# Attention ahead of two mixtures of experts: staggered slots on VectorE, GpSimd and ScalarE, later turning of probabilities, and two unread products ahead of each local turning

**Profiler page.** How to read it: one execution, slowest core, us unless ns; L and a number is a source line. 1 busy time by engine, 2 the same in 40 slices (tenths; PEclk the granted TensorE clock), 3 DMA queues, 4 the chain that set the end, 5 groups by cost and what they waited for, 6 DMA issues and landing times.

```text
span 812.5 us, 15472 instructions
## 1 busy us (share of the span) xinstructions
PE 745.4 (92%) x4867; PEld 613.7 (76%) x4868; DVE 492.9 (61%) x937; ACT 333.3 (41%) x430; POOL 195.6 (24%) x241
## 2 busy tenths in 40 slices
PE   2698889888999999999999988999999999999993
PEld 1477778678788887888877867678888888888883
DVE  4776776627966988879897876821426423455210
ACT  1244444434534644446452532022636535556221
POOL 4557373411011111111211100101112112221211
PEclk9998777967999999999999998989999999999997
DMA  9964312281861644537464430431345642561110
GB/s 260 267 181 113 106 59 80 91 326 43 320 262 41 213 174 142 179 118 228 161 238 152 150 130 13 162 99 53 140 141 173 209 142 72 207 209 73 39 39 17
DMA packets 46583, 118.26 MB, mean 146 GB/s; under 512 B 5943, under 2 KB 5943, under 8 KB 45840
## 3 DMA queue, kind: packets, MB, share of 16 engines
q1 hardware_dynamic: 35552, 88.32, 33.2%
q0 software_dynamic: 7200, 22.55, 8.0%
q10 hardware_dynamic: 3792, 6.87, 2.2%
HBM read 100.68 MB, written 18.09 MB: 146 GB/s over the span
## 4 chain that ended last, share of the span: by engine, by line
PE 61%; DVE 19%; issue 9%; ACT 3%; POOL 3%; DVEq 2%; DMA 1%; SPq 0%; POOLq 0%; ACTq 0%
PE psum L1150 15%; PE psum L1122 14%; PE psum L1128 8%; PE psum L1155 7%; PE psum L1137 3%; DVE w_lo L731 3%; DVE psum L889 2%; PE psum L1108 2%; PE psum L1053 2%; POOL prob L380 2%; PE psum L1046 2%; PE psum L1028 1%; DMA qT<-in_q_cols 1%; DVE l_now L889 1%; PE psum L1170 1%
## 5 line engine op out<-in xcount | busy, mean ns | idle before, releaser
L731 DVE TENSOR_TENSOR w_lo<-staged,w_hi 128x1024 f32 (+1 forms) x128 | 148.1, 1220 | 25.7 <-issue 23.0
L1150 PE MATMUL psum<-w_hi,hid_hi 128*128 128x512 f32 x352 | 141.7, 402 | 4.5 <-ACT hid_hi L592 2.9
L1122 PE MATMUL psum<-w_hi,x_hi 128*128 128x512 f32 x352 | 143.1, 407 | 1.6 <-ACT x_hi L571 1.6
L1122 PE MATMUL psum<-w_lo,x_hi 128*128 128x512 f32 x352 | 140.6, 399 | 0.0
L878 DVE TENSOR_TENSOR hid_lo<-psum,hid_hi 128x1024 fp32r<-128x1024 f32 x44 | 53.8, 1223 | 141.1 <-ACT hid_hi L592 141.1
L1150 PE MATMUL psum<-w_lo,hid_hi 128*128 128x512 f32 x352 | 137.9, 392 | 0.0
L542 ACT ACTIVATE w_hi<-staged 128x1024 f32 (+1 forms) x128 | 124.7, 1048 | 4.1 <-issue 3.7
L565 ACT ACTIVATE y_sb<-psum,gate_list 128x512 f32<-128x512 f32 x44 | 30.3, 689 | 203.6 <-PE psum L1155 200.6
L889 DVE CUSTOM_DVE_ANT_0 psum<-y_sb,wg 128x512 f32<-128x512 f32 x168 | 109.9, 728 | 0.0
L1128 PE MATMUL psum<-w_hi,x_lo 128*128 128x512 f32 x352 | 90.0, 398 | 3.4 <-DVE x_lo L872 3.4
L1155 PE MATMUL psum<-w_hi,hid_lo 128*128 128x512 f32 x352 | 87.1, 389 | 0.0
(11 more groups left out here) (170 smaller groups left out, 945.1 us busy)
## 6 DMA issues: line engine op xcount, KB each, us to landing
staged<-in_moe_w SPq DMA_DIRECT2D x128, 512.0 KB, 5.4
y_rows<-y_sb POOLq DMA_DIRECT2D x22, 256.0 KB, 4.7
v_win<-in_v_rows SPq DMA_DIRECT2D x36, 140.0 KB
staged<-in_v_rows SPq DMA_DIRECT2D x8, 576.0 KB
x_rows<-x_out ACTq DMA_DIRECT2D x18, 256.0 KB, 2.7
kT<-in_k_cols SPq DMA_DIRECT2D x3, 1164.0 KB, 13.8
qT<-in_q_cols SPq DMA_DIRECT2D x3, 1152.0 KB, 16.5
wg<-in_w_gate_t ACTq DMA_DIRECT2D x1, 2048.0 KB, 10.5
```

The costliest lines, as they stand in the source:

```text
L731: w.tensor_tensor(w_lo[:, at], staged[:, c * PIECE:(c + 1) * PIECE], w_hi[:, at].bitcast(F32), ALU.subtract).then_inc(lo_done[half], 1)
L1122: m.matmul(psum[:, c, :], x_hi[:, i, :], wt[:, o:o + 512], start=(i == 0 and wt is w_hi), stop=False)
L1150: m.matmul(psum[:, 5, :], hid_hi[:, i, :], wt[:, o:o + DM], start=(i == 0 and wt is w_hi), stop=False)
```

**Old kernel.**

- time, median of 3 runs: 808.87 us (806.44 to 815.7)
- the profiled execution: 814.17 us, its span 812.5 us
- PE busy: 745.4 us (92%)
- DVE busy: 492.9 us (61%)
- ACT busy: 333.3 us (41%)
- POOL busy: 195.6 us (24%)
- mean granted clock of PE: 0.942

**Computes.**

```python
# B, H, S, D = 4, 8, 576, 64; factor = 4
def sm_attn(qq, kk, vv):
    s = scale * np.matmul(qq, kk.transpose(0, 1, 3, 2))
    s = s - np.max(s, axis=-1, keepdims=True)
    a = np.exp(s)
    a = a / (np.sum(a, axis=-1, keepdims=True) + 1e-09)
    return np.matmul(a, vv)
q_d = q.reshape(B, H, Sd, factor, D).mean(axis=3)      # k_d, v_d likewise
out_up = np.repeat(sm_attn(q_d, k_d, v_d), factor, axis=2)
mask = np.abs(pos[:, None] - pos[None, :]) < factor
# out_local: the same softmax over all keys, with the scores outside mask at -1e9
attn_out = out_up + out_local

# N, D, E, F = 2304, 512, 8, 1024; layer 1 has an output gate as well, layer 2 has not
e_idx = np.argmax(x @ w_gate, axis=1)
out[mask] = gate_w[mask, None] * eom[mask, e, None] * (np.maximum(x[mask] @ w1[e], 0.0) @ w2[e])
```

**Change tried.** DVE, POOL and ACT are staggered: in slot k DVE takes the maxima of unit k and then the sums of unit k-1; POOL shifts unit k and normalises unit k-1; ACT takes the exponentials of unit k-1. PE turns unit k-3 (was k-2) and multiplies unit k-4 with v (was k-3), and the rings of probabilities, maxima and sums have four places instead of three. Ahead of each turning of a local unit, PE makes two products of 128x128 by 128x128 into a score bank that is free, and nobody reads them. The tables of DVE are made before the first unit instead of in slot 2, for which POOL counts first. The v rows of batch 0 are loaded behind its q and k, and added up by DVE in slot 2 instead of by POOL in slots 0 to 2.

```diff
+RING, TURN = 4, 3
-        for b, slots in enumerate(((0, 1, 2), (4, 5, 6), (11, 12, 13), (19, 20, 21))):
+        for b, slots in ((1, (4, 5, 6)), (2, (11, 12, 13)), (3, (19, 20, 21))):
...
             load_qk(0, slice(1, 2), qk_first[1])
-            load_v4(0)
             load_qk(0, slice(2, 3), qk_first[2])
             load_qk(0, slice(3, 4), qk_first[3])
+            load_v4(0)
...
             for slot in order.slots:
+                if slot == 2:
+                    load_v4(1)
+                    load_qk(2, slice(0, HP), qk_in[2])
...
 # POOL
             for k in order.slots:
                 if order.unit(k, "local"):
                     shift(k)
+                if order.unit(k - 1):
+                    normalise(k - 1)
                 if k in order.v_steps:
                     sum_v(*order.v_steps[k])
-                if order.unit(k):
-                    normalise(k)
...
 # ACT
             for k in order.slots:
-                if order.unit(k - 5, "local"):
-                    logits_out(order.units[k - 5][1])
-                if order.unit(k - 2):
-                    probs_out(k - 2)
-                if order.unit(k - 4, "local"):
-                    rows_out(order.units[k - 4][1])
-                if order.unit(k - 3, "pooled"):
-                    pooled_out(k - 3)
-                if order.unit(k):
-                    exps(k)
+                if order.unit(k - TURN - 3, "local"):
+                    logits_out(order.units[k - TURN - 3][1])
+                if order.unit(k - 1):
+                    exps(k - 1)
+                if order.unit(k - TURN):
+                    probs_out(k - TURN)
+                if order.unit(k - TURN - 2, "local"):
+                    rows_out(order.units[k - TURN - 2][1])
+                if order.unit(k - TURN - 1, "pooled"):
+                    pooled_out(k - TURN - 1)
...
 # DVE
+            def sum_first_v():
+                total = v_sum[:, 0, :, :]
+                dve.wait_ge(v4_in, 32)
+                chain.link(w.tensor_tensor(total, v4[:, :, 0, :], v4[:, :, 1, :], ALU.add))
+                chain.link(w.tensor_tensor(total, total, v4[:, :, 2, :], ALU.add))
+                w.tensor_tensor(total, total, v4[:, :, 3, :], ALU.add).then_inc(v_pooled, 1)
...
+            tables()
             pool_pair(0, 0)
             pool_pair(0, 1)
             for k in order.slots:
-                if k == 2:
-                    tables()
                 if order.unit(k):
                     maxima(k)
-                if order.unit(k - 3, "local"):
-                    add_pooled(k - 3)
-                if order.unit(k):
-                    sums(k)
+                if order.unit(k - 1):
+                    sums(k - 1)
+                if order.unit(k - TURN - 1, "local"):
+                    add_pooled(k - TURN - 1)
                 if order.unit(k + 2, "pooled"):
                     pool_pair(*order.units[k + 2][1:])
+                if k == 2:
+                    sum_first_v()
...
 # PE
-            def stay_busy(count):
+            def stay_busy(count, k=None):
+                if k:
+                    pe.wait_ge(s_read, min(k, order.n))
+                bank = 2 if k is None else 2 * ((k + 1) % 2)
                 for _ in range(count):
-                    m.matmul(psum[:, 2, 0:P], earlier[:, :], ones[:, :], start=True, stop=True)
+                    m.matmul(psum[:, bank, 0:P], earlier[:, :], ones[:, :], start=True, stop=True)
+            pe.wait_ge(tok_table, 11)
             for k in order.slots:
                 if order.unit(k):
                     scores(k)
-                if order.unit(k - 5, "local"):
-                    gate_logits(order.units[k - 5][1])
-                if order.unit(k - 2):
-                    turn_probs(k - 2)
-                if order.unit(k - 4, "local"):
-                    rows(order.units[k - 4][1], k - 4)
-                if order.unit(k - 3):
-                    times_v(k - 3)
+                if order.unit(k - TURN - 3, "local"):
+                    gate_logits(order.units[k - TURN - 3][1])
+                if order.unit(k - TURN, "local"):
+                    stay_busy(2, k)
+                if order.unit(k - TURN):
+                    turn_probs(k - TURN)
+                if order.unit(k - TURN - 2, "local"):
+                    rows(order.units[k - TURN - 2][1], k - TURN - 2)
+                if order.unit(k - TURN - 1):
+                    times_v(k - TURN - 1)
```

More of the change, by code:

```diff
@@ L72, in __init__ @@
         self.n = len(self.units)
-        self.slots = range(self.n + 5)
+        self.slots = range(self.n + TURN + 3)
         self.v_steps = {}
-        for b, slots in enumerate(((0, 1, 2), (4, 5, 6), (11, 12, 13), (19, 20, 21))):
+        for b, slots in ((1, (4, 5, 6)), (2, (11, 12, 13)), (3, (19, 20, 21))):
             for f, slot in enumerate(slots, 1):
@@ L156, in attention_moe @@
         k_pool = sb_early("k_pool", [P, HP, POOL_RING])
-        prob = [sb_early(f"prob{i}", [P, H, KS + 1]) for i in range(3)]
+        prob = [sb_early(f"prob{i}", [P, H, KS + 1]) for i in range(RING)]
         turned = [sb_early(f"turned{i}", [HALF, H * P]) for i in range(2)]
@@ L160, in attention_moe @@
         dprobT = [buf[:, 0:4 * SD].rearrange("p (s c n) -> p s c n", s=2, c=2) for buf in turned]
-        dprob = [sb_early(f"dprob{i}", [HALF, 2, 2, SD + 1]) for i in range(3)]
+        dprob = [sb_early(f"dprob{i}", [HALF, 2, 2, SD + 1]) for i in range(RING)]
         d_out = sb_early("d_out", [P, HP, N // FACTOR])
         xT = [sb_early(f"xT{i}", [P, HP, P]) for i in range(3)]
[L164 to L167, removed]
+        row_max = sb_early("row_max", [P, RING, H])
+        row_sum = sb_early("row_sum", [P, RING, H])
+        dmax = sb_early("dmax", [HALF, RING, 2, 2])
+        dsum = sb_early("dsum", [HALF, RING, 2, 2])
         mask_hi = sb_early("mask_hi", [P, KS])
@@ L209, in attention_moe @@
          s_exp, s_inv, s_norm, bank_full, bank_read, pv, out_read, x_ev, x_tr, x_copy,
-         l_mm, l_copy, cleared, ident_done, band_done) = [sem(n) for n in (
+         l_mm, l_copy, cleared, counted, ident_done, band_done) = [sem(n) for n in (
              "consts tok_table wg_in v4_in pooled v_part v_pooled scored s_read shifted_in "
              "s_exp s_inv s_norm bank_full bank_read pv out_read x_ev x_tr x_copy "
-             "l_mm l_copy cleared ident_done band_done").split()]
+             "l_mm l_copy cleared counted ident_done band_done").split()]
         (shifted, exp_done, z_ready, z_done, hot_ready, ranked, meta_ready, pairs_ready, row_ready, pairs_listed,
@@ L349, in _ @@
             g = nc.gpsimd
+            g.iota(iota_i[:, :], [[1, P]], base=0, channel_multiplier=0).then_inc(counted, 1)
+            g.iota(from_row_i[:, :], [[0, 1]], base=0, channel_multiplier=1).then_inc(counted, 1)
             g.memset(ident[:, :], 0.0).then_inc(cleared, 1)
@@ L372, in _ @@
             last.then_inc(tok_table, 1)
-            g.iota(iota_i[:, :], [[1, P]], base=0, channel_multiplier=0).then_inc(tok_table, 1)
-            g.iota(from_row_i[:, :], [[0, 1]], base=0, channel_multiplier=1).then_inc(tok_table, 1)
             def shift(k):
                 pool.wait_ge(s_read, k + 1)
-                g.tensor_tensor(prob[k % 3][:, :, 0:KS], prob[k % 3][:, :, 0:KS],
-                                row_max[:, k % 3, :].unsqueeze(2).to_broadcast([P, H, KS]),
+                g.tensor_tensor(prob[k % RING][:, :, 0:KS], prob[k % RING][:, :, 0:KS],
+                                row_max[:, k % RING, :].unsqueeze(2).to_broadcast([P, H, KS]),
                                 ALU.subtract).then_inc(shifted_in, 1)
@@ L386, in normalise @@
                 if order.unit(k, "local"):
-                    g.tensor_tensor(prob[k % 3][:, :, 0:KS], prob[k % 3][:, :, 0:KS],
-                                    row_sum[:, k % 3, :].unsqueeze(2).to_broadcast([P, H, KS]),
+                    g.tensor_tensor(prob[k % RING][:, :, 0:KS], prob[k % RING][:, :, 0:KS],
+                                    row_sum[:, k % RING, :].unsqueeze(2).to_broadcast([P, H, KS]),
                                     ALU.mult).then_inc(s_norm, 1)
                 else:
-                    g.tensor_tensor(dprob[k % 3][:, :, :, 0:SD], dprob[k % 3][:, :, :, 0:SD],
-                                    dsum[:, k % 3, :, :].unsqueeze(3).to_broadcast([HALF, 2, 2, SD]),
+                    g.tensor_tensor(dprob[k % RING][:, :, :, 0:SD], dprob[k % RING][:, :, :, 0:SD],
+                                    dsum[:, k % RING, :, :].unsqueeze(3).to_broadcast([HALF, 2, 2, SD]),
                                     ALU.mult).then_inc(s_norm, 1)
@@ L403, in sum_v @@
                 else:
-                    pool.wait_ge(v_part, b * (FACTOR - 2) + f - 1)
+                    pool.wait_ge(v_part, (b - 1) * (FACTOR - 2) + f - 1)
                     g.tensor_tensor(total, total, part, ALU.add).then_inc(v_part if f < FACTOR - 1 else v_pooled, 1)
@@ L517, in exps @@
```

(46 more changed lines are left out.)

**Estimate beforehand.** The prediction took the attention as bound by DVE's waiting at full clock and PE at half clock. Pairs save 17 us, tables 4, the v sum costs 3, last units and drain cancel: 18 us less, 791 us, range 776 to 808.

**Outcome.** Run time went down by 3.0%.

The kernel took 784.15 us (median of 4 runs, 783.17 to 787.01) where the kernel before took 807.65 us (median of 4, 806.25 to 815.7): 23.5 us less, ratio 0.9695 with a 95% interval of 0.9625 to 0.9764. The profiled execution has a span of 785.2 us for the changed kernel and of 812.5 us for the kernel before. The executions of the kernel before fall in two groups, 804 to 810 us at a mean granted clock of 0.948 to 0.959 and 813 to 817 us at 0.940 to 0.947, and the profiled one is of the second, so the traces lie 27.3 us apart where the medians show 23.5.

What follows compares the result with a forecast made beforehand.

Steps and rivals of the forecast that it cites:

- The pair: Attention at full clock: a local and a pooled unit fall from 8.8 to about 7.3 us, with DVE working 6.8 us.
- twelve pairs: Attention, high and low clock mixed: twelve pairs at about 7.9 us instead of about 9.3 save 17 us.
- The clock: PE in the attention: denser work should hold 2.4 GHz more often, but not always; no separate size given.
- the staggered order saves nothing at the low clock: Attention at 1.2 GHz: PE sets the pace at 10.8 us a pair, so the staggered order saves nothing.
- way to the slower side: Attention at low clock: PE-bound pairs of 11.9 us, kernel about 825 us; slower by over 1% given 0.09.
- The products: PE in the attention: two unread products add 0.56 us a pair at full clock, about twice that at half.
- The start: Before the first units: early tables save about 4 us; the v sum moved to DVE costs about 3 us.
- The last units: End of the attention: the last local units gain about 2 us.
- the drain: End of the attention: the deeper pipeline gives 2 us back when it drains.

**Why the prediction was right, and where its terms were off.**

**The main cause.** The attention was bound by a loop in program order: in each slot DVE took the maxima of a unit and then stood until POOL had subtracted them and ACT had taken the exponentials of the same unit, before it could sum. Taking the sums (and the exponentials and the normalising) one slot later, together with turning the probabilities on PE one slot later, removes that. Those two parts alone, on the kernel before, gave 785.38 us, a ratio of 0.9677; the whole change gave 784.15 us, a ratio of 0.9695. DVE's waits for exponentials between 30 and 160 us fell from 34.0 to 9.0 us with the whole change, and a pooled and a local unit take 6.5 us instead of 8.83 us where nothing else disturbs them. The gain does not hang on which executions are compared: the shortest of the kernel before on record is 803.86 us, the longest of the changed one 787.01 us.

**Neither of the two parts does it by itself.** With the later turning and all the rest of the change but the old order in the slots, the kernel took 813.0 us against 813.73 us for the kernel before: nothing. With the staggered order and all the rest but PE turning two units back as before, it took 799.19 us, ratio 0.9822: PE then waited 10.3 us at its turnings for probabilities that POOL had not yet normalised, the scores of the next unit stood behind the turning, and DVE waited 18.9 us for scores. The mean clock between 30 and 150 us was 0.90 there instead of 0.98, and no run separates its share of the 15 us from that of the waits. Spreading a chain of maxima, shift, exponentials, sums and normalising over two slots needs a consumer that is one slot later as well. The Trainium skill has the rule behind it, in "PSUM — Partial Sum Buffer", section "Engine vs sequencer instructions": matmuls start and complete in program order. The trace of that run agrees: one turning stood 2.85 us for POOL until 39.33 us, the next scores began behind it at 42.31 us, and DVE had stood 5.82 us for them.

**The pair.** The prediction put a pair (a local and a pooled unit) at 8.8 us before and 7.3 us after at full clock, with 6.8 us of DVE work. The direction and the reason held. The size was too small: DVE is busy for 4.90 of 5.00 us in steps of 6.5 us, so its work is 6.4 us and nearly nothing is left of waiting. Before the change, too, DVE was busy for only 6.54 of the 8.83 us from 42.21 us on; the 6.8 us came from a stretch of 20 us that does not end with a pair. The prediction also counted twelve pairs at a mean of 9.3 us before, for the low clock, and at 7.9 us after. Measured, the twelve steps from one local unit to the next, of which eleven are pairs, fell from 105.2 to 83.4 us: 21.8 us saved where 17 were forecast. The eleven pairs took 9.05 us each before and 7.17 us after. The largest of them after, 12.25 us, holds a wait of 6.07 us of DVE behind the load of the v rows of batch 1.

**The clock.** The prediction expected the high clock more often, as part of the reason for the gain. The mean granted clock between 30 and 150 us did rise from 0.84 to 0.98. It is not the main cause: with the two unread products put into the kernel before, the clock there rose to 0.89, most steps stayed at 8.83 us, and the time stayed (ratio 1.0009), though PE also stood 13.7 us ahead of those products.

The prediction read the pair of 8.8 us as one at 2.4 GHz. The profile's row of clocks does show 1.00 there, but PE's products took 1.24 us instead of the later 0.71 us, so it ran at its low speed, and the pair took the same 8.83 us as one at full speed from 59.86 us on. There the low clock was wholly hidden behind DVE's waiting. The prediction also held that the staggered order saves nothing at the low clock; the first pair fell from 8.82 to 5.90 us with PE at its low speed in both kernels. Later the low clock cost something: the three slowest pairs before, at 86, 119 and 129 us, took 10.0 to 10.1 us and not the 10.8 us that the prediction took from PE's scores. Executions of the kernel before with a mean clock of 0.940 to 0.947 took 813 to 817 us, and those with 0.948 to 0.959 took 804 to 810 us, so the clock goes with some 7 us even in that kernel; in which stretch is not shown. In the changed kernel, where PE and DVE are both full, the low clock counts: with the old start put back, a step in which the clock was 0.55 to 0.77 took 8.99 us instead of 6.53 us. The prediction's way to the slower side, a clock that stays low with PE at 11 us a pair or more, did not come.

**The products.** The prediction counted them as 0.56 us of PE a pair at full clock, in a denser PE; they took 0.64 us. In the steps of pairs they cost nothing, since DVE sets the same pace of 6.5 us without them. Where the pipeline drains, they add their own time to the chain: steps of 4.08 us with them and 3.55 us without. In all they are a loss: without them the changed kernel took 780.99 us instead of 784.15 us, and its clock in the attention was 0.95 instead of 0.98. The denser order of the work came with a clock of 0.94 to 0.95 without any product; the products add little to that and save no time.

**The start.** The prediction gave the new start 1 us: 4 us from making the tables early, less 3 us for adding up v on DVE. In proportion this term was mis-sized most. With the old start put back the kernel took 790.74 us, 6.6 us more; without products the same difference was 4.4 us (785.38 against 780.99 us, measured on two occasions). The prediction left out that v rows loaded ahead of the last q and k held up the pooling of the third pair of heads by 5.3 us (15.22 us before, 9.92 us after). In the changed kernel DVE's three adds of v took 1.22 us each (2.35 us each on POOL before), 3.7 us in all, but they cost nothing, because DVE then stood another 4.44 us for q of batch 1. That load, and not the tables or the sum, sets when the first local unit begins after the change. So the start itself brings the first local unit forward by 1.4 us with the products and 2.6 us without. Of the 4.9 us that the old start lost in the twelve steps, 3.8 us lie in two steps with PE at its low speed in a part of them; without products the old start lost nothing there (83.92 against 84.31 us), and the other 2.4 us came behind them, where both kernels do the same work. Whether the start has a hand in that low speed stays open.

**The last units.** The prediction gave the last local units a gain of 2 us and the drain of the deeper pipeline a loss of 2 us, nothing in all. From the thirteenth local unit to the last the traces show 25.0 us before and 18.3 us after, a gain of 6.7 us; from the last local unit's maxima to the routing 26.7 us before and 29.8 us after, a loss of 3.0 us, to which the products add.

**The sum.** 18 us were forecast, from 808.9 to 791 us, with a range of 776 to 808 us, and 23.5 us were measured by the medians. By the two traces, of which that of the kernel before is of its longer executions, it is 28.6 us: 3.2 to the first local unit, 21.8 in the twelve steps, 3.7 in the last units and the drain. The pair, the start and the last local units were all given too little gain; only the drain cost more than forecast, by 1 us. The forecast did not come near by errors that cancelled: it had the right mechanism and sizes that were too small.

**What to carry to other kernels.**

When engines walk through the same slots in program order, look for the engine that waits for another one's answer on the very unit that it has just handed over, and read its wait in the trace (here 34 us of DVE for exponentials). Move the second half of that work one slot back on every engine of the chain, and move the reader of its result back as well: beside the rest of the change, moving the reader without the chain was worth nothing and moving the chain without the reader 1.8% (0.9 to 2.7%), and both together, with nothing else changed, 3.2%. Raise a clock only where the engine with that clock holds the pace: unread products that lifted it from 0.84 to 0.89 gave no time, and beside a dense order they cost 3.2 us. Check a clock row against the time of one operation that repeats: here it read 1.00 where PE ran at half its later speed.

**What the runs showed of the hardware that was not expected.**

PE's clock can stay at its low level while the records show PE busy all the time. Before the change:

```profile
115.00:120.00 5.00, 5.00 (x49) 4.30 (x46) 4.17 (x7) 2.10 (x4) 1.90 (x2) 0.50 0.15 56
120.00:125.00 5.00, 5.00 (x58) 4.18 (x56) 3.02 (x5) 2.05 (x4) 2.24 (x2) 0.50 0.18 59
125.00:130.00 5.00, 5.00 (x61) 4.55 (x60) 4.15 (x7) 0.73 (x2) 1.14 (x1) 0.50 0.32 110
```

For 15 us PE is busy at 1.2 GHz and does not come back to 2.4 GHz, with 49 to 61 matmul records in 5 us; in the changed kernel PE is just as busy, with 101 records in 5 us, and keeps 1.00. The Trainium skill, in "TensorE: Matmul & The Clock Gate", section "What's actually happening", says that the throttled state is the default and that activity releases it. The start of the trace agrees: PE's first products run at half their later speed, and the speed rises once PE has been at work, at about 53 us. The three rows above differ: PE is busy for 5.00 of 5.00 us in each, and the clock stays at 0.50. What else differs between the two stretches was not tried one thing at a time, so the cause stays open.

The row of granted clocks cannot be taken as it stands for the first 50 us or so. In every one of the eight traces of this case eight score products of a pooled unit take 1.24 us within the first 30 us, under a granted clock of 1.00, and 0.71 us later under the same 1.00. Why the row reads 1.00 there is not shown.

The same addition of 72 x 1024 elements took 1.22 us on DVE and 2.35 us on POOL. The same conversion of 128 x 128 counts took 0.99 us on DVE at 1.35 us of the trace and 2.23 us at 21.19 us, where POOL was at work on v at the same time (its add began at 20.98 us and took 2.35 us). It took 2.22 to 2.35 us in all four traces with the old start, where POOL's add ran beside it, and 0.98 to 0.99 us in the four with the new one. That goes with POOL's work, but no run moves the conversion alone, so that the one slowed the other is not shown.
